# First block of the last stage: G's first quarter in halves, slot weights turned between other work, output matmuls grouped by terms

## Chip, cores and metric

One core of one Trainium2 chip. The metric is the device time of one execution in microseconds; lower is better. The profile is one execution, its times are counted from the start of its span.

## What is computed

```python
# attention with decay: state = gamma*state + k v^T ; y = scale * q state    (4 batches, 8 heads, 768 steps, 64 wide)
# x: the tokens, N = 3072, D = 512
logits = x @ phi                                   # 32 slots: 8 experts of 4
d = softmax over the tokens;  slot_input = d.T @ x
slot_out[e] = relu(slot_input[e] @ w1[e]) @ w2[e]  # w1: 512 x 1024, w2: 1024 x 512
c = softmax over the slots
x = c @ slot_out                                   # N x 512
h = x @ w_in                                       # 512 x 2048
g = h * sigmoid(1.702 h)
out = g @ w_out                                    # 2048 x 512
```

All of it in float32.

## The kernel before

Attention, logits and slot inputs take the first 129 us, the experts' two layers the time to 160 us. The change is in what follows. There x and h are never made in full: G = slot_out @ w_in (32 x 2048) is made once, and a block of 256 tokens gets h from G and its slot weights c. c is kept turned (cT) and stacked in high and low parts, and G (gst) likewise, so that one matmul in fp32r, the fast float32 form, multiplies both.

The names on the path:

- turn_c(i) (L643) turns 4 of the 24 tiles of c on TensorE; store_cT(i) (L845, ACT) copies them to cT. There are six of them.
- slout, slot_out as the experts leave it in PSUM, is copied by DVE (L1084), turned on TensorE (L656) and copied as sloutT (L1086).
- g_parts(i) (L659) multiplies sloutT with w_in's quarter i, four matmuls into four strips of 32 partitions; store_g_parts(i) (ACT) copies them to gpart; g_sum(i) (L673) adds the four strips by one matmul with a stacked identity; store_g_high(i) (ACT) writes the high part of G's quarter and stack_g(i) (L1093, DVE) subtracts it to get the low part, which is g_stored.
- hidden(n) (L681), two matmuls, makes h for step n (256 of the 2048 columns of h, 256 tokens) in bank 0. gate(n) (L873, ACT) makes z = g, high(n) (ACT, L794) its high part ghi, low(n) (L1120, DVE) its low part glo.
- w_out comes in eight tiles wraw[p]; split_weights(p) makes whi on ACT and wlo (L1099) on DVE.
- plain_step(n) (L707) adds, for two token tiles j and two 128-row pieces k, ghi x whi, ghi x wlo and glo x whi: 12 matmuls of 512 columns, tile by tile. Steps 0 to 7 are the first block of 256 tokens, three blocks are plain, the other nine run as products of seven (product_step, L734).

In block 0 the steps carry G's quarters 2 and 3 between the first and the second token tile, and hidden(n + 2). Everything is in one order per engine, written out by hand; semaphores join the engines. The DMA queue of SP takes, after the experts' weights: w_in 0, w_out 0, w_in 1, w_out 1, then w_out 2 and 3, w_in 2, w_out 4 and 5, w_in 3, w_out 6 and 7, the later ones behind waits for buffers.

## Time and profile before

| | us |
|---|---|
| median of 3 runs | 454.2 |
| lowest, highest | 453.93, 455.95 |
| profiled execution | 454.63 |
| its span | 452.5 |
| TensorE busy | 434.1 |
| 160 to 171 us: TensorE busy | 8.86 of 11 |
| 171 to 192 us: TensorE busy | 18.91 of 21 |

Times of rows are within the span; 2.1 us of the profiled execution lie outside it. PE is TensorE, PEld its weight loads. A TensorE row tells when matmuls begin and how long they are drawn, which overlaps the next one's start.

### The profile page before, as it was taken

How to read it: one execution, taken by the hardware profiler on the slowest of the kernel's cores; microseconds unless marked ns; L12 is line 12 of the kernel's file. 1: busy time of each engine (PE TensorE's matmuls, PEld its weight loads, DVE VectorE, ACT ScalarE, POOL GpSimd, SP SyncE). 2: the span in 40 equal slices, each digit the busy share in tenths (PEclk: the TensorE clock that was granted, in tenths of full speed). 3: DMA queues.
4: the chain of work that ended last, by engine and by line, in shares of the span. 5: the costliest groups of instructions: out<-in, count | busy, mean ns of one | idle time of the engine just before them, and what ended most of it. 6: DMA issues, size and time to landing. Idle time of an engine off the chain costs nothing.

```text
span 452.5 us, 10279 instructions
## 1 busy us (share of the span) xinstructions
PE 434.1 (96%) x4262; PEld 374.0 (83%) x4262; DVE 234.1 (52%) x433; ACT 216.1 (48%) x423; POOL 197.3 (44%) x268
## 2 busy tenths in 40 slices
PE   7799998999899997999999999999999999999996
PEld 6588787888753345688888999999999999999995
DVE  1335545555272025457675647474646474746463
ACT  1143333343313057566565655555565656565651
POOL 1644444444010000000002877777777767686860
PEclk8999999999999999999999999999999999999999
DMA  8989999999899996001010101010101010101011
GB/s 293 382 338 378 426 348 418 419 402 419 310 412 419 419 411 266 0 1 46 1 47 1 48 0 48 1 49 0 49 1 48 0 48 2 48 1 46 2 48 46
DMA packets 14477, 75.15 MB, mean 166 GB/s; under 512 B 1888, under 2 KB 2016, under 8 KB 7136
## 3 DMA queue, kind: packets, MB, share of 16 engines
q1 hardware_dynamic: 14288, 74.26, 41.3%
q8 instruction: 34, 0.56, 0.5%
q10 hardware_dynamic: 144, 0.25, 0.2%
q14 instruction: 11, 0.09, 0.1%
HBM read 68.21 MB, written 6.29 MB: 165 GB/s over the span
## 4 chain that ended last, share of the span: by engine, by line
PE 89%; DMA 5%; ACT 3%; DVE 2%; issue 1%; SPq 0%; DVEq 0%
PE bank L734 40%; PE bank L707 14%; PE bank L681 5%; PE bank L447 5%; PE bank L475 5%; DMA ring<-in_qkv_dram 4%; PE bank L609 3%; PE bank L638 3%; PE bank L500 3%; PE bank L461 2%; PE bank L490 2%; PE bank L509 2%; DMA dmask<-in_decay_dram 1%; PE bank L572 1%; PE bank L520 1%; PE bank L515 1%
## 5 line engine op out<-in xcount | busy, mean ns | idle before, releaser
L873 ACT ACTIVATE z<-bank 128x512 f32<-128x512 f32 x96 | 57.4, 598 | 102.1 <-PE bank L681 102.1
L428 POOL TENSOR_TENSOR z<-z 128x128 f32<-128x128 f32 x72 | 37.8, 525 | 147.9 <-ACT z L873 147.1
L794 ACT ACTIVATE ghi<-z 128x512 fp32r<-128x512 f32 (+1 forms) x168 | 90.0, 578 | 3.6 <-POOL z L433 2.6
L734 PE MATMUL bank<-wthi,glo 128*128 128x256 f32 x288 | 81.5, 283 | 0.0
L734 PE MATMUL bank<-wtlo,ghi 128*128 128x256 f32 x288 | 81.5, 283 | 0.0
L734 PE MATMUL bank<-wthi,ghi 128*128 128x256 f32 x288 | 81.5, 283 | 0.0
L1127 DVE TENSOR_TENSOR glo<-z,ghi 128x384 fp32r<-128x384 f32 x72 | 42.8, 595 | 70.6 <-POOL z L433 70.6
L430 POOL TENSOR_TENSOR z<-z 128x256 f32<-128x256 f32 x72 | 76.8, 1067 | 5.6
L734 PE MATMUL bank<-whi,ghi 128*128 128x256 f32 x216 | 61.1, 283 | 0.0
L734 PE MATMUL bank<-wlo,ghi 128*128 128x256 f32 x216 | 61.1, 283 | 0.0
L734 PE MATMUL bank<-whi,glo 128*128 128x256 f32 x216 | 61.1, 283 | 0.0
L1132 DVE TENSOR_TENSOR glo<-z,ghi 128x512 fp32r<-128x512 f32 x72 | 53.4, 742 | 13.0 <-ACT ghi L794 12.9
L734 PEld LDWEIGHTS bank<-wtlo,ghi 128*128 128x128 f32 x288 | 55.3, 192 | 0.0
L734 PEld LDWEIGHTS bank<-wthi,glo 128*128 128x128 f32 x288 | 55.3, 192 | 0.0
L734 PEld LDWEIGHTS bank<-wthi,ghi 128*128 128x128 f32 x288 | 55.3, 192 | 0.0
L964 DVE TENSOR_TENSOR probs<-bank,dmask 128x512 f32<-128x512 f32 x48 | 30.9, 686 | 37.4 <-PE bank L447 30.1
L408 POOL TENSOR_TENSOR qd<-ring,qtab 128x512 f32<-128x512 f32 x20 | 25.4, 1271 | 55.2 <-PE bank L475 42.0
L681 PE MATMUL bank<-cT,gst 128*128 128x256 f32 x192 | 40.1, 291 | 1.6 <-DVE gst L1093 1.6
L734 PEld LDWEIGHTS bank<-wlo,ghi 128*128 128x128 f32 x216 | 41.5, 192 | 0.0
L734 PEld LDWEIGHTS bank<-whi,glo 128*128 128x128 f32 x216 | 41.5, 192 | 0.0
L734 PEld LDWEIGHTS bank<-whi,ghi 128*128 128x128 f32 x216 | 41.5, 192 | 0.0
L707 PE MATMUL bank<-whi,ghi 128*128 128x512 f32 x96 | 38.0, 395 | 2.5 <-ACT whi L794 1.3
(128 smaller groups left out, 717.1 us busy)
## 6 DMA issues: line engine op xcount, KB each, us to landing
ring<-in_qkv_dram SPq DMA_DIRECT2D x23, 1024.0 KB, 8.3
w1a<-in_w_dram SPq DMA_DIRECT2D x16, 1024.0 KB, 9.8
w<-in_w_dram SPq DMA_DIRECT2D x14, 1024.0 KB, 8.4
out_dram<-ot SPq DMA_DIRECT2D x24, 256.0 KB, 2.0
win<-in_w_in_dram SPq DMA_DIRECT2D x4, 1024.0 KB, 14.4
wraw<-in_w_out_dram SPq DMA_DIRECT2D x8, 512.0 KB, 15.5
w<-in_w_dram SPq DMA_DIRECT2D x4, 512.0 KB, 8.9
ring<-in_qkv_dram SPq DMA_DIRECT2D x2, 512.0 KB, 6.0
```

Of the source, the lines that this page charges most:

```text
L408: nc.gpsimd.tensor_tensor(qd[:, g % 2], qT, qtab[:], ALU.mult).then_inc(qd_ready, 1)
L428: nc.gpsimd.tensor_tensor(a[:, 4, :], a[:, 0, :], a[:, 2, :], ALU.add).then_inc(s1_ready, 1)
L430: nc.gpsimd.tensor_tensor(a[:, 5:7, :], a[:, 0:8:4, :], a[:, 1:2, :].broadcast_to([P, 2, P]), ALU.subtract).then_inc(s2_ready, 1)
L447: last = pe.matmul(heads(j)[:, p, :], kT[64 * j:64 * j + 64, p, :], qT[64 * j:64 * j + 64, p, :], start=True, stop=True)
L681: last = pe.matmul(bank[:, 0, TB * j:TB * j + TB], gst[:, at_f:at_f + P], cT[:, TB * t:TB * t + TB], start=True, stop=True)
L707: last = pe.matmul(bank[:, 1 + s + j, :], left, right, start=(f == 0 and k == 0 and i == 0), stop=(f == HP - 1 and k == 1 and i == 2))
L734: last = pe.matmul(to, left, right, start=(opens and f == 0 and i == 0), stop=(f == HP - 1 and i == 2), skip_group_check=True)
L794: return nc.scalar.activation(dst, src, ACT.Copy)
L873: nc.scalar.activation(z[n % 4][:, 0:4, :].rearrange("p a t -> p (a t)"), bank[:, 0, :], ACT.Gelu_apprx_sigmoid).then_inc(gated, 1)
L964: nc.vector.tensor_tensor(probs[:, g % 2, j], heads(j), dmask[:, j], ALU.mult).then_inc(probs_ready, 1)
L1127: nc.vector.tensor_tensor(glo[n % 4][:, 1:4, :], z[n % 4][:, 1:4, :], ghi[n % 4][:, 0:3, :].bitcast(F32), ALU.subtract).then_inc(glo_a, 1)
L1132: nc.vector.tensor_tensor(glo[n % 4][:, 4:8, :], z[n % 4][:, 4:8, :], ghi[n % 4][:, 3:7, :].bitcast(F32), ALU.subtract).then_inc(glo_b, 1)
```

## The change

G's first quarter goes in two halves of 256 columns (parts, copy, sum, high, low), the parts' copies split between ACT and DVE; the later quarters' parts are copied by DVE. hidden(0) waits for both halves. Gate, high and low of step 0 go in halves too, each feeding two of four matmuls. whi of w_out 0 is made by DVE, and whi(n + 1) by ACT in step n. turn_c(0) moves ahead of the last turn_half, in the experts' stage; cT 1, 2 and 5 are copied by DVE, slout by ACT. Block 0 gets its own step, first_step: all four ghi x whi, then the four glo x whi, then the four ghi x wlo, with waits of their own ahead of each, and G's matmuls and hidden(n) between. g_sum(1) moves into step 0. w_in 1 is loaded ahead of w_out 0. No arithmetic is added or removed.

```diff
             load_win(0)
+            load_win(1)
             load_wout(0)
-            load_win(1)
             load_wout(1)
...
-            sp.wait_ge(gpart_done, 1)
+            sp.wait_ge(gpart0_done, 2)
...
+            def turn_c(i):
+                if i == 3:
+                    pe.wait_ge(cT_dve, 1)
+                if i == 4:
+                    pe.wait_ge(cT_dve, 2)
+                if i == 5:
+                    pe.wait_ge(cT_stored, 2)
+                to = bank[:, (2, 5, 4, 5, 4, 5)[i], :]
+                for n in range(4):
+                    last = pe.transpose(to[:, P * n:P * n + P], cst[:, 4 * i + n, :], ident)
+                last.then_inc(cT_done, 1)
...
+            for g in range(4):
+                first_half(g)
                 if g > 0:
                     turn_half(g - 1)
+            pe.wait_ge(c_stacked, 1)
+            turn_c(0)
+            turn_half(3)
...
             def g_parts(i):
                 pe.wait_ge(win_in[i], 16)
-                to = bank[:, (2, 7, 4, 6)[i], :]
-                if i > 1:
-                    pe.wait_ge(gpart_stored, i)
+                if i == 0:
+                    pe.wait_ge(cT_stored, 1)
+                    for j, k in product(range(2), range(KT)):
+                        last = pe.matmul(bank[32 * k:32 * k + 32, 2 + j, 0:HD], sloutT[:, k, :],
+                                         wins[0][:, k, HD * j:HD * j + HD], start=True, stop=True)
+                        if k == KT - 1:
+                            last.then_inc(gpart0_done, 1)
+                    return
+                to = bank[:, (3, 4, 6)[i - 1], :]
+                if i == 2:
+                    pe.wait_ge(cT_stored, 3)
+                if i == 3:
+                    pe.wait_ge(g_stored, 3)
                 for k in range(KT):
...
+            def g_sum_halves():
+                for j in range(2):
+                    r = slice(HD * j, HD * j + HD)
+                    pe.wait_ge((gpart0_low, gpart_stored)[j], 1)
+                    pe.matmul(bank[:, 6 + j, 0:HD], i44, gpart[:, r], start=True, stop=True).then_inc(g_done, 1)
...
+            def first_step(n):
+                a, b = ghi[n % 4], glo[n % 4]
+                def terms(i):
+                    for m in range(4):
+                        j, k = (m % 2, m // 2) if n == 0 else (m // 2, m % 2)
+                        if n == 0 and m == 0 and i == 0:
+                            pe.wait_ge(whi0_ready, 1)
+                            pe.wait_ge(ghi0_low, 1)
+                        if n == 0 and m == 2 and i == 0:
+                            pe.wait_ge(ghi_a, 1)
+                        if n == 0 and m == 0 and i == 1:
+                            pe.wait_ge(glo0_low, 1)
+                        if n == 0 and m == 2 and i == 1:
+                            pe.wait_ge(glo_a, 1)
+                        left = (a, b, a)[i][:, j + 2 * k, :]
+                        right = (whi, whi, wlo)[i][n][0][:, 2 * k:2 * k + 2, :].rearrange("p a d -> p (a d)")
+                        last = pe.matmul(bank[:, 1 + j, :], left, right, start=(n == 0 and i == 0 and k == 0),
+                                         stop=(n == HP - 1 and i == 2 and k == 1))
+                        if n == HP - 1 and i == 2 and k == 1:
+                            last.then_inc(out_done, 1)
+                if n in (2, 3, 5):
+                    if n > 2:
+                        pe.wait_ge(g_stored, 4 if n == 3 else 5)
+                    hidden(n + 1)
+                if n == 6:
+                    hidden(8)
+                if n == 7:
+                    hidden(9)
+                if n > 0:
+                    pe.wait_ge(whi_ready, n)
+                    pe.wait_ge(ghi_a, n + 1)
+                terms(0)
+                if n == 0:
+                    g_sum(1)
+                if n == 1:
+                    pe.wait_ge(g_stored, 3)
+                    hidden(2)
+                if n == 2:
+                    g_sum(2)
+                if n == 3:
+                    g_parts(3)
+                if n == 4:
+                    g_sum(3)
+                if n > 0:
+                    pe.wait_ge(glo_a, n + 1)
+                terms(1)
+                if n == 1:
+                    g_parts(2)
+                if n == 3:
+                    hidden(5)
+                if n == 5:
+                    hidden(7)
+                pe.wait_ge(wlo_ready, n + 1)
+                terms(2)
...
-                    if j == 0 and n == 0:
-                        g_parts(2)
-                    if j == 0 and n in (1, 3):
-                        g_sum(2 + n // 2)
-                    if j == 0 and n < HP:
-                        if n in (2, 4):
-                            pe.wait_ge(g_stored, n // 2 + 2)
-                        if n in (0,):
-                            pe.wait_ge(g_stored, 2)
-                        hidden(n + 2)
-                    if j == 0 and n == 2:
-                        g_parts(3)
...
             g_parts(0)
             turn_c(3)
-            g_sum(0)
-            g_parts(1)
+            g_sum_halves()
             turn_c(4)
-            pe.wait_ge(g_stored, 1)
+            pe.wait_ge(g_stored, 2)
             hidden(0)
             turn_c(5)
-            g_sum(1)
+            g_parts(1)
             hidden(1)
-            pe.wait_ge(cT_stored, TILES // 4)
-            for n in range(FIRST):
+            for n in range(HP):
+                first_step(n)
+            for n in range(HP, FIRST):
...
+            def store_g_high_half(j):
+                act.wait_ge(g_done, j + 1)
+                r = slice(HD * j, HD * j + HD)
+                copy(gst[:, r], bank[:, 6 + j, 0:HD]).then_inc(g_high, 1)
+            def gate_half(j):
+                r = slice(2 * j, 2 * j + 2)
+                act.wait_ge(h2_done, 1)
+                nc.scalar.activation(z[0][:, r, :].rearrange("p a t -> p (a t)"), bank[:, 0, HD * j:HD * j + HD],
+                                     ACT.Gelu_apprx_sigmoid).then_inc((gated0_low, gated)[j], 1)
+                act.wait_ge((gated0_low, gated)[j], 1)
+                copy(ghi[0][:, r, :], z[0][:, r, :]).then_inc((ghi0_low, ghi_a)[j], 1)
...
-            for i in range(3):
-                store_cT(i)
-            store_g_parts(0)
+            store_cT(0)
+            act.wait_ge(w2_done, E)
+            copy(slout[:], bank[:, 6, :]).then_inc(slout_stored, 1)
+            act.wait_ge(gpart0_done, 1)
+            copy(gpart[:, 0:HD], bank[:, 2, 0:HD]).then_inc(gpart0_low, 1)
+            store_g_high_half(0)
+            store_g_high_half(1)
             store_cT(3)
-            act.wait_ge(w2_done, E)
-            split_weights(0)
-            store_g_high(0)
-            store_g_parts(1)
             for n in range(FIRST):
                 t, f = divmod(n, HP)
-                gate(n)
-                high(n)
                 if n == 0:
+                    gate_half(0)
+                    gate_half(1)
+                else:
+                    gate(n)
+                    high(n)
+                if n in (1, 3, 5):
+                    store_g_high((n + 1) // 2)
+                if n == 1:
                     store_cT(4)
-                    store_g_high(1)
-                    store_cT(5)
-                if 0 < n < HP:
-                    split_weights(n)
-                if n == 1:
-                    store_g_parts(2)
-                if n == 2:
-                    store_g_high(2)
-                if n == 4:
-                    store_g_parts(3)
-                if n == 5:
-                    store_g_high(3)
+                if n < HP - 1:
+                    split_weights(n + 1)
...
-            dve.wait_ge(w2_done, E)
-            nc.vector.tensor_copy(slout[:], bank[:, 6, :]).then_inc(slout_stored, 1)
+            def store_cT(i):
+                dve.wait_ge(cT_done, i + 1)
+                nc.vector.tensor_copy(cT[:, 512 * i:512 * i + 512], bank[:, (2, 5, 4, 5, 4, 5)[i], :]).then_inc(cT_dve, 1)
+            store_cT(1)
             dve.wait_ge(sloutT_done, 1)
             nc.vector.tensor_copy(sloutT[:].rearrange("p k s -> p (k s)"), bank[:, 7, 0:P]).then_inc(sloutT_stored, 1)
+            def store_g_parts(i):
+                dve.wait_ge(gpart_done, i)
+                dve.wait_ge(g_done, i + 1)
+                nc.vector.tensor_copy(gpart[:], bank[:, (3, 4, 6)[i - 1], :]).then_inc(gpart_stored, 1)
             def stack_g(i):
...
+            store_cT(2)
+            dve.wait_ge(gpart0_done, 2)
+            nc.vector.tensor_copy(gpart[:, HD:D], bank[:, 3, 0:HD]).then_inc(gpart_stored, 1)
+            dve.wait_ge(wout_in[0], 16)
+            nc.vector.tensor_copy(whi[0][0][:], wraw[0][:]).then_inc(whi0_ready, 1)
+            stack_g_half(0)
+            stack_g_half(1)
             split_weights(0)
-            stack_g(0)
-            for n in range(FIRST):
+            low_half(0)
+            low_half(1)
+            store_g_parts(1)
+            store_cT(5)
+            for n in range(1, FIRST):
                 t, f = divmod(n, HP)
                 low(n)
-                if n == 0:
-                    stack_g(1)
-                if n == 2:
-                    stack_g(2)
-                if n == 5:
-                    stack_g(3)
-                if 0 < n < HP:
+                if n in (1, 3, 5):
+                    stack_g((n + 1) // 2)
+                if n in (2, 4):
+                    store_g_parts(n // 2 + 1)
+                if n < HP:
                     split_weights(n)
                 if t > 0 and f == 2:
```

Before the first output matmul, TensorE's order was, from slot output's turn (L656) on:

```order
L656 MATMUL bank<-small,slout 128x32 x3
L648 MATMUL bank<-small,cst 128x128 [waits cT_stored]
L648 MATMUL bank<-small,cst 128x128 x3
L666 MATMUL bank<-win_102,sloutT 32x512 [waits win_in0,sloutT_stored]
L666 MATMUL bank<-win_102,sloutT 32x512 x3
L648 MATMUL bank<-small,cst 128x128 [waits cT_stored]
L648 MATMUL bank<-small,cst 128x128 x3
L673 MATMUL bank<-gpart,small 128x512 [waits gpart_stored]
L666 MATMUL bank<-win_103,sloutT 32x512 [waits win_in1]
L666 MATMUL bank<-win_103,sloutT 32x512 x3
L648 MATMUL bank<-small,cst 128x128 [waits cT_stored]
L648 MATMUL bank<-small,cst 128x128 x3
```

Now, from G's first parts (L677) to hidden(0) (L712):

```order
L677 MATMUL bank<-win_102,sloutT 32x256 [waits cT_stored,win_in0,sloutT_stored]
L677 MATMUL bank<-win_102,sloutT 32x256 x7
L643 MATMUL bank<-small,cst 128x128 [waits cT_dve]
L643 MATMUL bank<-small,cst 128x128 x3
L704 MATMUL bank<-gpart,small 128x256 [waits gpart0_low]
L704 MATMUL bank<-gpart,small 128x256 [waits gpart_stored]
L643 MATMUL bank<-small,cst 128x128 [waits cT_dve]
L643 MATMUL bank<-small,cst 128x128 x3
L712 MATMUL bank<-cT,gst 128x256 [waits g_stored]
```

The second quarter's parts, which stood ahead of hidden(0), now follow it, and two half sums stand for one. On DVE, from the copy of sloutT to the low part of step 0's gate, stood before:

```order
L1086 COPY sloutT<-bank 128x128 [waits sloutT_done]
L1099 TENSOR_TENSOR wlo_137<-wraw_105,whi_121 128x1024 [waits whi_ready]
L1093 TENSOR_TENSOR gst<-bank,gst 64x512 [waits g_high]
L1120 TENSOR_TENSOR glo_157<-z_153,ghi_161 128x512 [waits ghi_a]
L1093 TENSOR_TENSOR gst<-bank,gst 64x512 [waits g_high]
```

and now:

```order
L1167 COPY sloutT<-bank 128x128 [waits sloutT_done]
L1163 CAST cT<-bank 128x512 [waits cT_done]
L1269 COPY gpart<-bank 128x256 [waits gpart0_done]
L1271 CAST whi_121<-wraw_105 128x1024 [waits wout_in0]
L1187 TENSOR_TENSOR gst<-bank,gst 64x256 [waits g_high] x2
L1193 TENSOR_TENSOR wlo_137<-wraw_105,whi_121 128x1024 [waits whi0_ready]
L1220 TENSOR_TENSOR glo_157<-z_153,ghi_161 128x256 [waits ghi0_low]
L1220 TENSOR_TENSOR glo_157<-z_153,ghi_161 128x256 [waits ghi_a]
L1172 COPY gpart<-bank 128x512 [waits g_done,gpart_done]
L1163 CAST cT<-bank 128x512 [waits cT_done]
```

G's subtraction now stands ahead of wlo, but behind a cast that waits for w_out's tile. The third place is TensorE in step 0, which began so:

```order
L681 MATMUL bank<-cT,gst 128x256 [waits gated]
L681 MATMUL bank<-cT,gst 128x256
L707 MATMUL bank<-whi_121,ghi_161 128x512 [waits wlo_ready,whi_ready,glo_a,ghi_a,cT_stored]
L707 MATMUL bank<-wlo_137,ghi_161 128x512
L707 MATMUL bank<-whi_121,glo_157 128x512
```

and begins now:

```order
L712 MATMUL bank<-cT,gst 128x256 [waits gated]
L712 MATMUL bank<-cT,gst 128x256
L734 MATMUL bank<-whi_121,ghi_161 128x512 [waits ghi0_low,whi0_ready]
L734 MATMUL bank<-whi_121,ghi_161 128x512
L734 MATMUL bank<-whi_121,ghi_161 128x512 [waits ghi_a]
L734 MATMUL bank<-whi_121,ghi_161 128x512
L697 MATMUL bank<-gpart,small 128x512 [waits gpart_stored]
L734 MATMUL bank<-whi_121,glo_157 128x512 [waits glo0_low]
```

The first output matmul asks for whi and half of ghi alone, and g_sum(1) stands behind the first term.

## Rows read from the trace of the kernel before

**Rows 1.** The page, part 1: busy us of each engine.

```profile
PE 434.1 (96%) x4262; PEld 374.0 (83%) x4262; DVE 234.1 (52%) x433; ACT 216.1 (48%) x423; POOL 197.3 (44%) x268
```

**Rows 2.** The page, part 5: a group; busy, mean ns | idle before, releaser.

```profile
L707 PE MATMUL bank<-whi,ghi 128*128 128x512 f32 x96 | 38.0, 395 | 2.5 <-ACT whi L794 1.3 <-ACT cT L794 1.3
```

**Rows 3.** Stretches: us; busy PE, PEld, DVE, ACT, POOL; PEclk, DMA, GB/s.

```profile
160.00:171.00 11.00, 8.86 (x60) 4.97 (x56) 4.07 (x6) 7.56 (x14) 0.00 (x0) 1.00 1.02 413
171.00:192.00 21.00, 18.91 (x87) 12.84 (x88) 10.77 (x13) 13.11 (x20) 0.00 (x0) 1.00 0.29 118
```

**Rows 4.** Timeline of TensorE: start, us, instruction, [idle before <-releaser].

```profile
144.76 0.66 PE L621 MATMUL bank<-small,hs 128*128 128x128 f32 x4
145.64 0.66 PE L621 MATMUL bank<-small,hs 128*128 128x128 f32 x4 [0.22 <-ACT hs L840]
...
160.09 1.09 PE L648 MATMUL bank<-small,cst 128*128 128x128 f32 x8
161.02 1.03 PE L656 MATMUL bank<-small,slout 128*128 128x32 f32 x8
...
162.46 1.06 PE L666 MATMUL bank<-win,sloutT 128*32 128x512 f32 x8
163.45 0.66 PE L648 MATMUL bank<-small,cst 128*128 128x128 f32 x4
...
167.72 0.51 PE L681 MATMUL bank<-cT,gst 128*128 128x256 f32 x2 [0.78 <-DVE gst L1093]
168.07 0.60 PE L648 MATMUL bank<-small,cst 128*128 128x128 f32 x4
...
171.04 0.50 PE L707 MATMUL bank<-whi,ghi 128*128 128x512 f32 x1 [1.27 <-ACT cT L794]
```

**Rows 5.** Timeline of TensorE in the first block and at its end.

```profile
180.62 0.47 PE L707 MATMUL bank<-whi,ghi 128*128 128x512 f32 x1 [1.27 <-ACT whi L794]
180.93 0.39 PE L707 MATMUL bank<-wlo,ghi 128*128 128x512 f32 x1
...
191.05 0.51 PE L681 MATMUL bank<-cT,gst 128*128 128x256 f32 x2 [0.78 <-DVE gst L1093]
...
201.74 0.40 PE L681 MATMUL bank<-cT,gst 128*128 128x256 f32 x2
```

**Rows 6.** Timelines of DVE (first two) and ACT: copies, gate, weights' low part.

```profile
160.23 0.69 DVE L1084 COPY slout<-bank 128x512 f32<-128x512 f32 x1 [13.48 <-PE bank L638]
...
179.14 1.23 DVE L1099 TENSOR_TENSOR wlo<-wraw,whi 128x1024 fp32r<-128x1024 f32 x1
...
163.59 0.60 ACT L794 ACTIVATE gpart<-bank 128x512 f32<-128x512 f32 x1 [0.43 <-PE bank L666]
...
168.27 0.60 ACT L873 ACTIVATE z<-bank 128x512 f32<-128x512 f32 x1 [1.25 <-PE bank L681]
168.90 0.63 ACT L794 ACTIVATE ghi<-z 128x512 fp32r<-128x512 f32 x1
```

**Rows 7.** The chain that ended last, in order of time: start, us, what.

```profile
176.88 0.87 PE bank L673 x2
...
194.56 2.75 PE bank L707 x12
```

**Rows 8.** Groups by form, and DVE's timeline for the cast.

```profile
L794 ACT ACTIVATE ghi<-z 128x384 fp32r<-128x384 f32 x72 | 37.0, 513 | 0.0
L794 ACT ACTIVATE c<-bank 128x256 f32<-128x256 f32 x18 | 6.8, 379 | 5.7 <-PE bank L734 5.7
L1149 DVE TENSOR_TENSOR u<-bank,c 128x256 f32<-128x256 f32 x9 | 3.7, 409 | 0.0
...
134.51 0.56 DVE L1068 CAST cst<-cn 128x768 fp32r<-128x768 f32 x1
```

**Rows 9.** SP's load of w_in's second quarter, the queue's third: start, us to landing.

```profile
L351 SPq DMA_DIRECT2D win<-in_w_in_dram x1: 432/432/432, 145.7 to 145.7; - x1
...
DMA to landing us min/median/max: 18.9/18.9/18.9
```

More of the change, by code:

```diff
@@ L230, in build @@
         gpart_done = sem("gpart_done")
+        gpart0_done = sem("gpart0_done")
+        gpart0_low = sem("gpart0_low")
         gpart_stored = sem("gpart_stored")
@@ L625, in _ @@
             pe.wait_ge(slinT_stored, 1)
-            for g in range(5):
-                if g < 4:
-                    first_half(g)
+            def turn_c(i):
[11 more added lines that the diff above has]
+                first_half(g)
                 if g > 0:
                     turn_half(g - 1)
+            pe.wait_ge(c_stacked, 1)
+            turn_c(0)
+            turn_half(3)
             for e in range(E):
@@ L641, in _ @@
                 last.then_inc(w2_done, 1)
-            def turn_c(i):
-                if i >= 2:
-                    pe.wait_ge(cT_stored, i - 1)
-                for n in range(4):
-                    last = pe.transpose(bank[:, 4 + i % 2, P * n:P * n + P], cst[:, 4 * i + n, :], ident)
-                last.then_inc(cT_done, 1)
-            pe.wait_ge(c_stacked, 1)
-            turn_c(0)
             turn_c(1)
@@ L670, in g_sum @@
             def g_sum(i):
+                if i == 2:
+                    pe.wait_ge(cT_dve, 3)
                 pe.wait_ge(gpart_stored, i + 1)
-                pe.matmul(bank[:, (3, 6, 5, 7)[i], :], i44, gpart[:], start=True, stop=True).then_inc(g_done, 1)
+                pe.matmul(bank[:, (7, 5, 7)[i - 1], :], i44, gpart[:], start=True, stop=True).then_inc(g_done, 1)
+            def g_sum_halves():
[3 more added lines that the diff above has]
+                    pe.matmul(bank[:, 6 + j, 0:HD], i44, gpart[:, r], start=True, stop=True).then_inc(g_done, 1)
             def hidden(n):
@@ L1091, in stack_g, with stack_g_half @@
                 low = gst[64:128, at_n:at_n + 512]
-                dve.wait_ge(g_high, i + 1)
-                nc.vector.tensor_tensor(low, bank[64:128, (3, 6, 5, 7)[i], :], low.bitcast(F32),
+                dve.wait_ge(g_high, i + 2)
+                nc.vector.tensor_tensor(low, bank[64:128, (7, 5, 7)[i - 1], :], low.bitcast(F32),
+                                        ALU.subtract).then_inc(g_stored, 1)
+            def stack_g_half(j):
+                r = slice(HD * j, HD * j + HD)
+                low = gst[64:128, r]
+                dve.wait_ge(g_high, j + 1)
+                nc.vector.tensor_tensor(low, bank[64:128, 6 + j, 0:HD], low.bitcast(F32),
                                         ALU.subtract).then_inc(g_stored, 1)
             def split_weights(p):
-                dve.wait_ge(whi_ready, p + 1)
+                dve.wait_ge(whi_ready if p > 0 else whi0_ready, max(p, 1))
                 nc.vector.tensor_tensor(wlo[p][0][:], wraw[p][:], whi[p][0][:].bitcast(F32),
@@ L1121, in low, with low_half @@
                                         ALU.subtract).then_inc(glo_a, 1)
+            def low_half(j):
+                r = slice(2 * j, 2 * j + 2)
+                dve.wait_ge((ghi0_low, ghi_a)[j], 1)
+                nc.vector.tensor_tensor(glo[0][:, r, :], z[0][:, r, :], ghi[0][:, r, :].bitcast(F32),
+                                        ALU.subtract).then_inc((glo0_low, glo_a)[j], 1)
             def low_a(n):
```

21 lines of the change are left out of this document (9 added, 12 removed).

## Prediction, made before the changed kernel ran

> **What bounds the kernel now.** Read the page's first part before anything else: TensorE is busy for 434.1 us, 96% of the span [rows 1]. So only two things can move the time by more than a trifle: work taken off TensorE, and the places where TensorE stands still. The page's costliest groups and the timeline say where it stands still: the matmuls of L707, the plain blocks', have 2.5 us of idle time ahead of them, put down to ACT [rows 2], and those of L681, the hidden layer's, twice 0.78 us, by DVE's G [rows 4, 5]. The third view, the stretches, puts those stalls around the last stage's start: from 160 to 171 us TensorE is busy 8.86 of 11.00 us, from 171 to 192 us 18.91 of 21.00 us, with the clock granted at 1.00 (2.4 GHz) in both, and the DMA engines full in the first (413 GB/s) [rows 3]. The timeline of TensorE then gives the marks that I work from [rows 4]: slot weights and slot output turned at 160.09 and 161.02, G's first parts at 162.46, the first hidden matmul (L681) at 167.72, the first output matmul (L707) at 171.04. In the first block itself there are two more stalls, before 180.62 and before 191.05, and the block ends where the hidden matmuls of its successor start, at 201.74 [rows 5]. From there on TensorE never waits, so what is gained by 201.74 is kept to the end.
>
> **The change, part by part.** I follow the same marks through the new order.
>
> Slot weights. turn_c(0) now stands between turn_half(2) and turn_half(3). Two turns took 0.93 us (160.09 to 161.02), so one is 0.46 us. turn_half(2) starts at 144.76 and issues for as long, to 145.22; turn_half(3) could start only at 145.64, when ACT had hs ready [rows 4]. The 0.42 us hole takes the 0.46 us turn: cost 0.04 at most, and I take none. It frees nothing by itself, because the next mark hangs on slout: DVE copied it from 160.23 in 0.69 us [rows 6]; ACT does the same 128x512 copy from PSUM in 0.60 us [rows 6]. Mark 161.02 becomes 160.93, and G's first parts go from 162.46 to 162.37. The bound is 0 gain here; nothing stands ahead of it on ACT but cT(0), turned 15 us earlier.
>
> G's first quarter. Before, 5.26 us lie between 162.46 and 167.72 [rows 4]: parts, copy and sum of the whole quarter, whi and wlo of block 0 on ACT and DVE ahead of G's high and low parts. After: the second half's parts are out as late as the whole was, 1.13 us after their start (162.46 to ACT's 163.59), so at 163.50; DVE copies 256 columns in about 0.42 us (409 ns, [rows 8]), to 163.92. TensorE sums the halves in 0.43 us each (half of 0.87, [rows 7]) after turn_c(3), to about 164.9; ACT's half copies take 0.38 us each [rows 8], to 165.3. DVE meanwhile has whi of block 0: it must wait for that weight tile, which is now third in the queue. The third, before, was the second w_in tile, which lands at 145.73 + 18.9 = 164.6 [rows 9]; wout's tile should land then, since the bytes ahead of it are the same. The cast of 1024 columns on DVE has no row; 768 columns took 0.56 us [rows 8], which is the lower end, 0.75 in proportion the upper; 256 columns took 409 ns on DVE, so it is not in proportion, and I take 0.7. That gives 165.3, just when ACT's halves are there. The two half subtractions then take 0.42 us and, overlapped, 0.35 more: 166.07, and TensorE's first hidden matmul starts at 166.1 for 167.72. Gain 1.6 us, between 1.5 and 1.7 by the ends of the cast.
>
> A rule speaks against the halves. The rows show 128x256 on ACT from PSUM at 379 ns beside 0.60 us for 128x512 [rows 6, 8], so two halves cost 0.16 us more than the whole. The Trainium skill, "VectorE: DVE Perf Modes", section on the TRN2 errata, says that ScalarE and VectorE pay a fixed latency per instruction and advises operands of 512 elements and more. An estimate from the ScalarE figures of this page of the Trainium skill is 0.36 us (PSUM) and 0.40 us (SBUF) for 256 columns; gate and high part in halves would then take 1.5 us in series, 0.3 us more than whole. It agrees with the row on the size; what it leaves to the trace is who waits for the whole, below.
>
> From the first hidden matmul to the first output matmul. Before, 3.32 us: ACT did gate (0.61), high part (0.63), then cT, G and cT copies, and L707 waited for the last cT [rows 4, 6]. After, ACT starts 0.55 us behind the hidden matmul (167.72 to 168.27), at 166.65, and does 0.38 + 0.40 + 0.38 + 0.40 us (0.40 down from 513 ns at 384 columns and 0.63 us at 512, [rows 6, 8]); both gates are done at 167.75, the second high half at 168.2. TensorE does turn_c(5) and the second quarter's parts meanwhile: 166.1 + 0.35 + 0.44 + 1.0 = 167.9; so ACT is hidden, the second hidden pair takes 0.34, and the first output matmul starts at 168.24 instead of 171.04. Its operands (first high half at 167.45, whi0 at 165.3) are there. Start of the block: 2.8 us earlier.
>
> The block itself. Before it lasted 171.04 to 201.74, 30.70 us. Its two stalls are shown as 1.27 and 0.78 us. A matmul is drawn 0.39 us long, but twelve in a row take 2.75 us, 0.23 us each [rows 5, 7]; so 0.16 us more stand still each time: 1.43 and 0.94 us. The first is put down to ACT's whi, but that was the next step's; step 2 asks for its wlo too, which DVE made at 179.14 to 180.37 [rows 6], behind G's third quarter. Now wlo is asked for last, after eight matmuls, and whi a step ahead. The second waited for G's last quarter, now summed in step 4 and needed in step 5. What comes in: the second quarter's sum (0.87 us), before outside, and a short wait ahead of it. Its parts are out at 168.0, but DVE copies them behind low_half(1) (ghi at 168.2 + 0.42) in 0.69 us, 169.3; TensorE arrives at 168.24 + 0.08 + 4 x 0.23 = 169.24: about 0.1 us. Block: 30.70 - 1.43 - 0.94 + 0.87 + 0.1 = 29.3 us, so it ends at 197.5 instead of 201.74, **4.2 us earlier**. What is late next: walking ACT and DVE through the steps, G's third and last quarters are stored some 0.3 us before TensorE asks (179.7 for 180.0, 187.6 for 187.9); everything else has 0.5 us or more. DVE takes over some 5 us of copies and has about 21 us of work in the 29 us, ACT about 20. I allow up to 0.9 us for three margins missed by 0.3.
>
> On SP the second w_in load only passes the first w_out load; w_in's fourth load is released by the second half's parts at 163.5, as before. POOL is untouched.
>
> **Sum.** Span 452.5 - 4.2 = 448.3; around it lie 454.63 - 452.5 = 2.1 us: 450.4 for the profiled execution, which stood 0.4 above the median of 454.2. Forecast 450.0 us.
>
> **Rivals.** First, waits that are no longer free. The block's steps now carry some 20 more wait points between terms. After a real wait the second matmul follows 0.31 us behind the first instead of 0.23 (180.62 to 180.93, [rows 5]). If satisfied waits cost about that too, 20 x 0.1 = 2.0 us come back: 452.0. Against it: before, the start of each step has such waits and keeps the 0.23 spacing. Second, part of the gain lost to ACT and DVE margins and a slower cast together: 0.9 + 0.1 us, 451.0, inside the forecast's range.
>
> Third, the one that ends slower: whi of block 0 stands on DVE ahead of G's subtraction, and waits for a transfer. Before, that tile was second in the queue and nothing critical stood behind it. Each microsecond that it lands after 164.6 moves 166.1, and with it the end. The win is gone from 168.8 on. At 413 GB/s [rows 3] the three 0.5 MB tiles behind it are 3.8 us and the next 1 MB tile 2.5; if it landed only with these, the time would be 450.0 + 6.3 = 456.3 us. The row against it is the third transfer's own landing [rows 9], which fits its place in the queue. The Trainium skill, "DMA: Bandwidth & Descriptors", section on queues, rings and completion order, says that descriptors are consumed in ring order but completion isn't FIFO per issuing engine, by which a landing behind its successors is possible. The landing read here shows none.
>
> That the change does not do what it says: the halves could bring nothing where TensorE waits for both (it does, for two increments of g_stored), so that only the reordering counts. It is in the sum: the halves' worth is mostly the shortened chain of copies.
>
> **How the numbers follow.** A comparison of this kernel can tell about 0.5%, 2.3 us, from no change. Forecast with its bounds (449.0 to 451.5): 0.80. Better than that, if cast and margins all fall well: 0.04. Waits not free, 452.0: 0.07, half on either side of 451.9. The tile late by one or two places, 451.3 to 452.6: 0.07, likewise. The slow case, 456.3: 0.02. So faster 0.89, same 0.09, slower 0.02; the range 449.0 to 452.0 leaves out the better case, the slow one and half of two others, under 2 in 10.
>
> **What would show it.** In the profile after: the first hidden matmul near 166.1, the first output matmul near 168.2, the hidden pair that opens the second block near 197.5, no TensorE idle group by ACT whi or cT, at most 0.3 us each by DVE gst, and DVE's cast near 0.7 us directly after 164.6. It is wrong if the cast starts late, if matmul spacing at terms' borders is above 0.23, or if a new stall shows in the steps with G's quarters.

## The result and the profile after

| | before | changed |
|---|---|---|
| median of 20 runs | 455.55 us | 452.44 us |
| lowest, highest | 453.2, 458.31 | 450.14, 456.55 |
| profiled execution, its span | 454.63, 452.5 | 452.1, 449.9 |

The ratio is 0.9938, with a 95% interval of 0.9917 to 0.996: faster by 0.62%, 2.8 us by the ratio (the two medians as they stand differ by 3.1). The forecast was 4.2 us less, 450.0 us, with a range from 449.0 to 452.0; the time lies 0.4 us above that range.

The page of the changed kernel, first part (busy time and share of the span), the chain that ended last by engine, and the one group of matmuls in the last stage with more than 0.1 us of idle time ahead of it:

```profile
PE 435.0 (97%) x4272; PEld 376.0 (84%) x4272; DVE 238.7 (53%) x442; ACT 213.2 (47%) x420; POOL 197.3 (44%) x268
...
PE 87%; DMA 10%; DVE 1%; issue 0%; SPq 0%; ACT 0%; DVEq 0%
...
L712 PE MATMUL bank<-cT,gst 128*128 128x256 f32 x192 | 38.9, 284 | 1.4 <-DVE gst L1187 1.4
```

TensorE's work is the same within 0.9 us [rows 1]. The 2.5 us of idle time of the output matmuls, put down to ACT [rows 2], are gone, and so is the stall of 0.78 us at 191.05 [rows 5]; 1.4 us are left, ahead of the first hidden pair, by DVE's G. The two stretches of the changed kernel, where [rows 3] had 8.86 and 18.91 us of busy TensorE:

```profile
160.00:171.00 11.00, 9.39 (x77) 5.65 (x69) 6.46 (x12) 5.04 (x11) 0.00 (x0) 1.00 1.02 412
171.00:192.00 21.00, 21.00 (x97) 14.55 (x98) 13.70 (x17) 14.33 (x22) 0.00 (x0) 1.00 0.34 138
```

The second stretch has no idle TensorE at all. Now TensorE's timeline, the marks that answer to [rows 4, 5]: start, duration, operation and the idle time ahead:

```profile
160.93 0.66 PE L643 MATMUL bank<-small,cst 128*128 128x128 f32 x4
161.71 1.08 PE L668 MATMUL bank<-small,slout 128*128 128x32 f32 x8
...
163.19 1.07 PE L677 MATMUL bank<-win,sloutT 128*32 128x256 f32 x16
...
167.59 0.51 PE L712 MATMUL bank<-cT,gst 128*128 128x256 f32 x2 [1.44 <-DVE gst L1187]
...
169.80 1.09 PE L734 MATMUL bank<-whi,ghi 128*128 128x512 f32 x4
...
179.13 1.02 PE L697 MATMUL bank<-gpart,small 128*128 128x512 f32 x2
...
199.15 0.40 PE L712 MATMUL bank<-cT,gst 128*128 128x256 f32 x2
```

From 199.15 to the end of the span are 250.75 us; from 201.74 of before, 250.76. The hidden pair of these two rows opens the second block of 256 tokens. So whatever is gained up to it is kept, as forecast, and nothing is gained later. T0 is from here on the time of TensorE's first turn behind the experts (160.09 before, 160.93 here). Marks are given as distances from T0, because T0 itself differs from execution to execution, from 159.58 to 163.62 us among all that follow, and of what stands ahead of it the change moves only turn_c(0). The forecast's marks are its times less the 160.09 of before; "second block" is the hidden pair that opens it:

| | first hidden pair | first output matmul | second block |
|---|---|---|---|
| before | +7.63 | +10.95 | +41.65 |
| forecast | +6.0 | +8.15 | +37.4 |
| changed | +6.66 | +8.87 | +38.22 |

Of 3.43 us gained, 0.97 lie ahead of the first hidden pair (forecast 1.6), 1.11 up to the first output matmul (1.2), 1.35 in the block (1.4).

The first hidden pair is 0.65 us later than forecast. What it waited for is told by the changed kernel's chain of waits (start, duration, what), and by DVE's and ACT's groups around it (busy time, mean ns of one, idle time ahead):

```profile
146.57 19.45 DMA wraw<-in_w_out_dram
166.02 0.02 issue
166.05 0.69 DVE whi L1271
166.74 0.03 issue
166.77 0.78 DVE gst L1187 x2
167.55 0.04 issue
167.59 0.51 PE bank L712 x2
```

```profile
L1187 DVE TENSOR_TENSOR gst<-bank,gst 64x256 fp32r<-64x256 f32 x2 | 0.8, 424 | 0.0
L868 ACT ACTIVATE gst<-bank 128x256 fp32r<-128x256 f32 x2 | 0.8, 384 | 1.1 <-PE bank L704 1.0
...
L1271 DVE CAST whi<-wraw 128x1024 fp32r<-128x1024 f32 x1 | 0.7, 693 | 1.3 <-DMA wraw<-in_w_out_dram 1.3
```

The cast took 0.69 us (0.7 was taken), the halves 0.38 on ACT, 0.42 on DVE. But the tile had landed only when the cast began, at 166.05 and not at 164.6, and DVE stood still for 1.3 us with both halves of G's subtraction queued behind the cast.

### The profile page after: what moved, and what is told of

It is laid out like the page before. It is cut to its first block, busy times and chain, and to the rows that moved or that the text cites. A ratio compares the mean times of both kernels' runs of the same rounds, so it can differ in the third digit from the quotient of the medians.

```text
span 449.9 us, 10297 instructions
## 1 busy us (share of the span) xinstructions
PE 435.0 (97%) x4272; PEld 376.0 (84%) x4272; DVE 238.7 (53%) x442; ACT 213.2 (47%) x420; POOL 197.3 (44%) x268
## 4 chain that ended last, share of the span: by engine, by line
PE 87%; DMA 10%; DVE 1%; issue 0%; SPq 0%; ACT 0%; DVEq 0%
PE bank L808 40%; PE bank L793 10%; DMA ring<-in_qkv_dram 6%; PE bank L712 5%; PE bank L734 5%; PE bank L454 5%; PE bank L482 5%; DMA wraw<-in_w_out_dram 4%; PE bank L616 3%; PE bank L507 3%; PE bank L468 3%; PE bank L516 2%; PE bank L497 2%; PE bank L579 1%; PE bank L527 1%; PE bank L522 1%
## 5 line engine op out<-in xcount | busy, mean ns | idle before, releaser
L435 POOL TENSOR_TENSOR z<-z 128x128 f32<-128x128 f32 x72 | 37.8, 525 | 144.5 <-ACT z L954 143.7
L868 ACT ACTIVATE ghi<-z 128x512 fp32r<-128x512 f32 (+2 forms) x169 | 90.3, 577 | 3.6 <-POOL z L440 2.6
L712 PE MATMUL bank<-cT,gst 128*128 128x256 f32 x192 | 38.9, 284 | 1.4 <-DVE gst L1187 1.4
L440 POOL TENSOR_TENSOR z<-z 128x128 f32<-128x128 f32 x72 | 34.1, 474 | 5.6
```

What stands on the lines that cost most here:

```text
L435: nc.gpsimd.tensor_tensor(a[:, 4, :], a[:, 0, :], a[:, 2, :], ALU.add).then_inc(s1_ready, 1)
L440: nc.gpsimd.tensor_tensor(a[:, 7, :], a[:, 3, :], a[:, 6, :], ALU.subtract).then_inc(s4_ready, 1)
L712: last = pe.matmul(bank[:, 0, TB * j:TB * j + TB], gst[:, at_f:at_f + P], cT[:, TB * t:TB * t + TB], start=True, stop=True)
L868: return nc.scalar.activation(dst, src, ACT.Copy)
```

## The experiments

Every kernel's time is given with its ratio to the kernel before on its own chip; one thousandth is 0.46 us. Medians come from different chips, so kernels are compared by their ratios, whose intervals are wide, and by their marks from T0, each read from one profiled execution.

**Theory A**: the first hidden pair hangs on w_out 0's landing, through the cast that stands ahead of G's subtractions on DVE. **Rival**: it hangs on the chain of halves (parts, copies, sums, high parts), and the landing only falls together with it.

**1. The subtractions ahead of the cast**, on the changed kernel:

```diff
-            dve.wait_ge(wout_in[0], 16)
-            nc.vector.tensor_copy(whi[0][0][:], wraw[0][:]).then_inc(whi0_ready, 1)
             stack_g_half(0)
             stack_g_half(1)
+            dve.wait_ge(wout_in[0], 16)
+            nc.vector.tensor_copy(whi[0][0][:], wraw[0][:]).then_inc(whi0_ready, 1)
```

> The changed kernel with DVE's two G subtractions ahead of its cast of whi 0. Marks are counted from the slot-weight turn behind the experts' last matmul (160.93 in the changed kernel's profile, where hidden(0) starts at +6.66, the first output matmul at +8.87, the second block at +38.2). Theory A (the cast, which waits for the w_out tile, holds G's low part): hidden(0) at about +5.7, right behind ACT's second high half and one subtraction, and the second block at about +37.3, so 0.9 us less in all. Rival B (hidden(0) is held by ACT's halves or the sums, the tile's landing only coincides): +6.66 stays, no change in time.

T0, the first hidden pair and the pair that opens the second block:

```profile
161.37 0.66 PE L643 MATMUL bank<-small,cst 128*128 128x128 f32 x4
...
167.09 0.51 PE L712 MATMUL bank<-cT,gst 128*128 128x256 f32 x2 [0.50 <-DVE gst L1187]
...
198.69 0.40 PE L712 MATMUL bank<-cT,gst 128*128 128x256 f32 x2
```

Measured: hidden pair +5.72, first output matmul +7.93, second block +37.32; median 450.85 us, ratio 0.9907 (0.9872 to 0.9943).

**2. The old order of loads**: w_out 0 second in the queue, w_in 1 third, the DVE order as changed.

```diff
             load_win(0)
-            load_win(1)
             load_wout(0)
+            load_win(1)
```

> The changed kernel with the load order of before: w_out 0 ahead of w_in 1. Theory A: the tile of w_out lands some 2.5 us earlier (1 MB at 410 GB/s), DVE casts right behind its copy of the parts, and hidden(0) moves to about +5.7 as in the run beside it; w_in 1 lands 1.3 us later, at about +5.1, before its parts are wanted (+6.6): 0.9 us less in all. Rival B: no change. Rival C (w_in 1 was needed early): the second quarter's parts start late and the first output matmul falls behind +8.87.

Measured: hidden pair +5.73, second block +37.26; median 451.66 us, 0.9912 (0.988 to 0.9943). One edit takes the cast out of the way, the other brings the tile earlier; all that they share is the wait for the landing, and both bring 0.9 us at the second block: theory A is shown, the rival is out.

**3. The kernel before, with two lines of DVE swapped**: wlo of step 2 ahead of G's third quarter. It is to tell which operand the stall ahead of 180.62 [rows 5] waited for; the profile's label gave it to ACT's whi.

```diff
-                if n == 2:
-                    stack_g(2)
                 if 0 < n < HP:
                     split_weights(n)
+                if n == 2:
+                    stack_g(2)
```

> The kernel before, with one swap: in step 2 DVE makes wlo 2 ahead of G's third quarter's low part. Theory (the stall of 1.27 us before step 2 is wlo's, not ACT's whi as the profile says): the stall goes, and nothing else, so 1.3 to 1.4 us less than before, 0.3%. Rival (it is ACT's whi, behind gate and G): the stall and the time stay.

The output matmuls with whi and ghi of this kernel from 171 to 202 us, where [rows 2] had 1.3 us by whi and 1.3 by cT, then DVE's rows of that step, then T0 and the pair that opens the second block:

```profile
L707 PE MATMUL bank<-whi,ghi 128*128 128x512 f32 x35 | 13.9, 398 | 1.3 <-ACT cT L794 1.3
```

```profile
176.72 1.23 DVE L1099 TENSOR_TENSOR wlo<-wraw,whi 128x1024 fp32r<-128x1024 f32 x1 [0.26 <-ACT whi L794]
178.63 0.69 DVE L1093 TENSOR_TENSOR gst<-bank,gst 64x512 fp32r<-64x512 f32 x1 [0.69 <-ACT gst L794]
```

```profile
160.31 1.09 PE L648 MATMUL bank<-small,cst 128*128 128x128 f32 x8
...
200.37 0.40 PE L681 MATMUL bank<-cT,gst 128*128 128x256 f32 x2
```

The stall put down to whi is gone though ACT's order is the same. Second block +40.06, 1.59 us earlier than before (1.43 was forecast for this stall; where the other 0.16 come from is open); median 453.61 us, 0.9962 (0.9929 to 0.9994). The prediction's reading, that it was wlo, is shown.

**4. The changed kernel with all of a step's waits at its start again.**

```diff
                 if n > 0:
                     pe.wait_ge(whi_ready, n)
                     pe.wait_ge(ghi_a, n + 1)
+                    pe.wait_ge(glo_a, n + 1)
+                    pe.wait_ge(wlo_ready, n + 1)
...
-                if n > 0:
-                    pe.wait_ge(glo_a, n + 1)
...
-                pe.wait_ge(wlo_ready, n + 1)
+                if n == 0:
+                    pe.wait_ge(wlo_ready, 1)
```

> The changed kernel, where steps 1 to 7 wait for glo and wlo ahead of their first matmul instead of ahead of the term that uses them; order of matmuls unchanged. Theory (the terms' order is worth what it lets wlo be late): stalls of 0.8 to 0.95 us ahead of steps 1, 3 and 5, by DVE's wlo, 2.0 to 2.7 us more in all. Rival (ACT and DVE are ahead of TensorE anyway, the order of terms is worth nothing): at most 0.3 us more.

TensorE's waits in the steps and ahead of the first hidden pair in that kernel (us in total, times, longest):

```profile
PE bank L734 <- DVE wlo L1194: 3.0, 4, 0.9
PE bank L712 <- DVE gst L1188: 1.6, 1, 1.6
```

Second block +42.25, 4.0 us later than in the changed kernel, where 2.0 to 2.7 were expected from three stalls. There are four (ahead of steps 1, 2, 3 and 5), drawn as 3.0 us in all; 0.13 more come from a later first hidden pair, and the 0.9 left are some 0.2 for each stall that the rows don't draw. Median 455.74 us, 1.0007 (0.9975 to 1.0039), no faster than the kernel before. In this order of the work, asking for each operand only at the matmuls that need it is worth the whole gain.

**5. w_out 0 one place later in the queue**, behind w_out 1.

```diff
-            load_wout(0)
             load_wout(1)
+            load_wout(0)
```

> The changed kernel with w_out 0 loaded one place later, behind w_out 1. Theory A (the changed kernel's hidden(0) hangs on that tile's landing, one cast and two half subtractions ahead of it): 0.5 MB at 410 GB/s is 1.3 us, so hidden(0) at about +7.9 from the turn behind the experts (changed kernel +6.66), the second block at about +39.4 (+38.2), 1.2 us more. Rival B: unchanged, since the tile came long before it was needed.

DVE's cast and TensorE's hidden pair there, where T0 is 163.62:

```profile
170.12 0.69 DVE L1271 CAST whi<-wraw 128x1024 fp32r<-128x1024 f32 x1 [2.67 <-DMA wraw<-in_w_out_dram]
...
171.66 0.51 PE L712 MATMUL bank<-cT,gst 128*128 128x256 f32 x2 [2.82 <-DVE gst L1187]
```

Hidden pair +8.04, second block +39.62: 1.4 us late for 0.5 MB more ahead, and the stall is 1.4 us longer. In this kernel each microsecond that the tile is late is passed on whole to the end of the block. Median 454.95 us, 0.9965 (0.9936 to 0.9994).

**6. Experiment 1, with the first hidden pair waiting for G's first half alone.**

```diff
-            pe.wait_ge(g_stored, 2)
+            pe.wait_ge(g_stored, 1)
             hidden(0)
...
+            pe.wait_ge(g_stored, 2)
             hidden(1)
```

> DVE's G subtractions ahead of the cast of whi 0, and hidden(0), which reads only G's first 256 columns, waits for the first half alone; hidden(1) waits for both. If what is left ahead of hidden(0) is the second half's subtraction: hidden(0) at about +5.3 (with the swap alone +5.72), first output matmul +7.5 (+7.93), second block +36.9 (+37.3): 0.4 us less than the swap alone, and the fastest version. Rival (ACT's cT 3 and gate take the place of the wait): the hidden matmul moves, the output matmul does not, no gain.

Hidden pair +5.29, first output matmul +7.67 (0.26 earlier than in experiment 1), but second block +37.34 against +37.32: nothing is kept. Two rows show who took over: the weight load of the next turn waits for ACT's cT, and the sum of G's second quarter for DVE's copy of the parts:

```profile
167.84 0.42 PEld L643 LDWEIGHTS bank<-small,cst 128*128 128x128 f32 x4 [0.16 <-ACT cT L869]
...
171.19 1.12 PE L697 MATMUL bank<-gpart,small 128*128 128x512 f32 x2 [0.35 <-DVE gpart L1173]
```

Median 452.14 us, 0.9901 (0.9865 to 0.9936).

**7. Are the halves worth what two instructions cost more than one?** Three kernels: G's first quarter whole in the changed kernel, the same on experiment 1, and gate, high and low part of step 0 whole on experiment 1. G whole also means one copy of the parts on ACT instead of one half each on ACT and DVE.

```diff
-                    for j, k in product(range(2), range(KT)):
-                        last = pe.matmul(bank[32 * k:32 * k + 32, 2 + j, 0:HD], sloutT[:, k, :],
-                                         wins[0][:, k, HD * j:HD * j + HD], start=True, stop=True)
+                    for k in range(KT):
+                        last = pe.matmul(bank[32 * k:32 * k + 32, 2, :], sloutT[:, k, :],
+                                         wins[0][:, k, :], start=True, stop=True)
```

(copy, sum, high part and subtraction whole likewise)

> The changed kernel with G's first quarter whole again: four matmuls of 512 columns, one copy on ACT, one sum, one high part, one low part; order of the queues unchanged, whi 0's cast ahead of the low part. Theory A (in the changed kernel the tile's landing covers the chain of G's parts): hidden(0) at +6.5 to +6.8, time as the changed kernel within 0.2 us; the halves bring nothing there. Rival (the halves shorten the chain): +7.3 or later, 0.7 us more.

> As the run with G's first quarter whole, with the low part ahead of the cast of whi 0. Theory A: the landing is off the chain, so now the halves' worth shows: parts out at +3.4, copy +4.0, sum +5.0, high part +5.7, low part +6.4, hidden(0) at about +6.5 against +5.72 with halves; 0.8 us more than the swap with halves. Rival (halving costs what it gives, by the fixed part of each instruction): +5.7 to +5.9.

```diff
-                    gate_half(0)
-                    gate_half(1)
+                    gate(0)
+                    high(0)
...
-            low_half(0)
-            low_half(1)
+            low(0)
```

> The changed kernel with G's subtractions ahead of the cast on DVE (the earlier experiment with hidden(0) at +5.72 us from TensorE's turn behind the experts, the second block's first hidden pair at +37.32), and gate, high and low part of step 0 whole again. Theory: the gate's halves save nothing, as TensorE is busy with the turn and the second quarter's parts until about +7.6 us, and ACT's whole gate (0.61 us) and high part (0.63 us) end near +7.5: first output matmul at +7.9 as with halves, second block at +37.3, the time equal or 0.1 us less. Rival: the halves are needed, since the four first matmuls ask for both halves only two by two; then the first output matmul comes 0.2 to 0.4 us later and the second block at +37.6.

| | hidden pair | first output | second block | median us, ratio |
|---|---|---|---|---|
| changed | +6.66 | +8.87 | +38.22 | 452.44, 0.9938 (0.9917 to 0.996) |
| G whole in it | +6.71 | +8.91 | +38.26 | 452.78, 0.9918 (0.9889 to 0.9946) |
| experiment 1 | +5.72 | +7.93 | +37.32 | 450.85, 0.9907 (0.9872 to 0.9943) |
| G whole in it | +6.59 | +8.80 | +38.20 | 452.77, 0.9923 (0.9893 to 0.9952) |
| gate whole in it | +5.72 | +7.93 | +37.24 | 450.59, 0.9894 (0.9849 to 0.994) |

T0 and the first hidden pair of the kernel with G whole on experiment 1:

```profile
159.58 0.66 PE L643 MATMUL bank<-small,cst 128*128 128x128 f32 x4
...
166.17 0.50 PE L709 MATMUL bank<-cT,gst 128*128 128x256 f32 x2 [0.98 <-DVE gst L1266]
```

G's halves bring nothing in the changed kernel (0.04 us), since there the tile lands later than either chain is done, and 0.88 us where the landing is off the chain. The gate's halves bring nothing there either: TensorE is still at G's second quarter's parts. Rows of the kernel with the gate whole, ACT's and then TensorE's:

```profile
165.97 0.60 ACT L950 ACTIVATE z<-bank 128x512 f32<-128x512 f32 x1 [0.57 <-PE bank L712]
166.60 0.63 ACT L864 ACTIVATE ghi<-z 128x512 fp32r<-128x512 f32 x1
```

```profile
166.30 1.06 PE L688 MATMUL bank<-win,sloutT 128*32 128x512 f32 x8
167.29 0.51 PE L712 MATMUL bank<-cT,gst 128*128 128x256 f32 x2
167.64 1.10 PE L730 MATMUL bank<-whi,ghi 128*128 128x512 f32 x4
```

The whole high part is ready at 167.23, TensorE asks at 167.64. The Trainium skill, "VectorE: DVE Perf Modes", section on the TRN2 errata, advises against operands under 512 elements. For the gate that advice agrees with the marks by 0.08 us at most, which is within what marks of one kernel differ by; for G's quarter, where three engines wait for each other in turn, halves were 0.88 us faster.

**8. turn_c(0) behind the experts again**, on experiment 1 (ACT copies slout first, then cT).

```diff
-            turn_c(0)
             turn_half(3)
...
+            turn_c(0)
             turn_c(1)
```

> The same earlier experiment with turn_c(0) back behind the experts, ahead of turn_c(1); ACT copies slout first and cT(0) then. Theory (the prediction's step): the turn only filled a hole ahead of the last turn_half, and what decides behind the experts is slout's copy; two turns end at +0.93 us, when slout is copied, instead of one at +0.46: slot output turned at about +0.93 against +0.78, hidden(0) at +5.8 to +5.9 against +5.72, the second block at +37.4 to +37.5. Rival: the turn was worth its whole 0.46 us: hidden(0) at +6.2, the second block at +37.8.

Hidden pair +5.76, second block +37.35 (+5.72 and +37.32 with the turn moved); median 451.71 us, 0.991 (0.9873 to 0.9947). The move is worth 0.03 us behind T0: slout's copy hides the turn. Ahead of T0 it costs nothing either: from the last but one turn_half to the first matmul of the second expert layer TensorE took 1.46 us before (144.76 to 146.22) and 1.47 us with the turn in between (145.59 to 147.06).

**9. Both cures, and the changed kernel again, on one chip.**

```diff
             load_win(0)
-            load_win(1)
             load_wout(0)
+            load_win(1)
...
-            dve.wait_ge(wout_in[0], 16)
-            nc.vector.tensor_copy(whi[0][0][:], wraw[0][:]).then_inc(whi0_ready, 1)
             stack_g_half(0)
             stack_g_half(1)
+            dve.wait_ge(wout_in[0], 16)
+            nc.vector.tensor_copy(whi[0][0][:], wraw[0][:]).then_inc(whi0_ready, 1)
```

> Both cures of w_out 0's landing at once: G's subtractions ahead of the cast on DVE, and w_out 0 loaded ahead of w_in 1 again. Theory: one cure is enough, the second finds nothing left: marks as with one (hidden(0) at +5.7, second block at +37.3). On one chip with the changed kernel itself it should be 0.9 us faster than that, about 0.2 per cent: ratio to the kernel before about 0.992 where the changed kernel has 0.994. Rival: with the tile early, the second quarter's weights (w_in 1, now third) hold g_parts(1), by its landing near +5.2 us no earlier than TensorE asks at +6.2: then the same marks too, unless it lands late, with an idle time at g_parts(1).

> The changed kernel itself beside the one with both cures, on the same chip. If the position of the transfers against TensorE differs from execution to execution, the tile w_out 0 lands anywhere between +4.5 and +5.2 us from TensorE's turn behind the experts (it landed at +5.12), hidden(0) starts 1.54 us behind it, at +6.0 to +6.7, and the second block at +37.5 to +38.3. If the landing is fixed by its place in the queue, it is +5.1 again.

Both cures: +5.72 and +37.32, as with one; median 452.51 us, 0.9922 (0.9897 to 0.9948). The changed kernel again: +6.78 and +38.30; median 451.75 us, 0.9917 (0.9888 to 0.9946). The 0.98 us between their marks is not seen in their medians, whose intervals are 2.3 and 2.6 us wide. The cures are shown as 0.9 us less behind T0, and no version is shown faster than the changed kernel as a whole.

**What fixes the landing.** The second profile of the changed kernel shows what the landing hangs on. The weight load of the experts' last matmuls, which read the last tile of w2, then DVE's cast, T0 being 161.15:

```profile
160.15 0.16 PEld L660 LDWEIGHTS bank<-w,hT_high 128*32 128x32 f32 x8 [1.18 <-DMA w<-in_w_dram]
```

```profile
166.38 0.69 DVE L1271 CAST whi<-wraw 128x1024 fp32r<-128x1024 f32 x1 [1.41 <-DMA wraw<-in_w_out_dram]
```

TensorE waited for the last w2 tile until 160.15, finished 1.0 us later, and w_out 0, whose end is 2.5 MB behind that tile in the same queue, was there 6.23 us after it: +5.23. That is 421 GB/s, and the queue moved 421 GB/s from 150 to 160 us and 408 from there to 166.4. The first 2.5 MB behind the w2 tiles had landed, from T0, at (time of issue and time to landing, the latter given to 0.1 us):

| weight load's idle time ahead of the last w2 matmuls | executions | landing |
|---|---|---|
| 0.58 to 1.52 us, put down to w's transfer | 9 (the changed kernel twice, experiments 2, 4, 5, 6, two of 7, 8) | +5.14 to +5.26 |
| 0.30 to 0.37, as between any two groups | 5 (before, experiments 1, 3, one of 7, both cures) | +4.43 to +4.84 |

Where TensorE waits for the last w2 tile, T0 and the landing hang on the same stream, and their distance is fixed by bytes; where TensorE is later than the stream, the distance shrinks. This is read from fourteen executions; no run forced it, so it is the best reading and not shown by an edit.

## Why the prediction was right and wrong

- **Bound and place**: right. The gain is all between T0 and the second block, the rest takes 250.75 against 250.76 us.
- **Slot weights moved, cost and gain none**: right (0.03 us, experiment 8). The slot output's turn comes 0.78 us behind T0, where 0.84 was forecast, and the hole in the experts' stage took turn_c(0) for 0.01 us.
- **G's first quarter: wrong, and the step is "wout's tile should land then, since the bytes ahead of it are the same"**. The bytes were the same, but 164.6 is 4.54 us behind TensorE's turn only in an execution in which TensorE had not waited for w2. In the changed kernel the landing was at +5.12 and +5.23 (the starts of the cast), so this term of the sum gave 0.97 us instead of 1.6. The prediction named the sign itself: wrong if the cast starts late. With the landing at +5.2, the prediction's own steps (cast 0.7, subtractions 0.77) give +6.7, which is what was measured. The cast, the halves and their prices were right; that the halves' worth is in the gain was not, since in the changed kernel G's halves bring nothing. A landing time had been carried over as if it were fixed from the span's start, though it moves against TensorE's work.
- **First hidden pair to first output matmul**: 2.21 us, forecast 2.14, 3.32 before. It is also 2.21 with the gate whole (experiment 7), so the gate's halves have no part in it; what is left are the copies moved off ACT, the second quarter's parts behind the first hidden pair and the shorter list of waits, which no run took apart. (The prediction's "both gates are done at 167.75" adds up to 167.81; nothing hangs on it.)
- **The block**: 29.35 us, forecast 29.3; both old stalls gone, no margin missed. The two thin margins of 0.3 us came out at 0.31 each: G's third quarter is stored at 181.52 for 181.83, the last at 189.60 for 189.91. That the first stall was wlo and not whi is shown by experiment 3; that the second went because G's last quarter is summed a step earlier is read from the rows, no run tested it.
- **Rivals**: waits between terms are free when satisfied: the four wlo matmuls from 172.82 to the next at 173.75 take 0.93 us, 0.23 each. The third rival, the cast of a late tile ahead of DVE's subtraction, had the right mechanism. Its reason, a landing out of turn, and its sizes were wrong: the tile came in its turn and cost 0.65 us, where the prediction had 6.3 us for the slow case and 451.3 to 452.6 us, with a chance of 0.07, for one or two places. That the measured 452.44 lies there, and near the 452.0 of the waits rival, is luck. Landings kept the order of the queue (162.2, 164.8 and 166.05 for its first three tiles), which agrees with "descriptors are consumed in ring order" of the Trainium skill, "DMA: Bandwidth & Descriptors", section on queues, rings and completion order. A completion out of order, of which it warns, no run here shows. "The halves bring nothing" was given no chance of its own; for the changed kernel it holds.
- **The level**: the span was 1.6 us over the forecast's 448.3, 0.77 from the marks and 0.84 from T0, which the prediction took as fixed. The ratio, too, was worse than forecast, 0.9938 against 0.9908: the gain in the marks, 3.43 us, lies within its interval (1.8 to 3.8 us), the forecast's 4.2 outside. That the median of before is 454.2 us in 3 runs and 455.55 in 20 moves the level, not the ratio. The late landing alone would have left the time inside the range (450.0 + 0.65); it is outside because T0, whose shift has no shown cause, and the level of before came on top.

Left open: whether T0 itself is moved by the change. It was 160.09 and 160.31 in the two executions of the kernel before and of experiment 3, 159.58 to 162.37 in eleven of the changed kernel and its variants, and 163.62 in experiment 5, whose edit touches only loads behind the experts' weights.

## What to carry to other kernels

Read a landing as a distance from the engine that will ask for it, and ask whether that engine was itself waiting for the same queue: if it was, the distance followed here from the bytes between, and that is the value to plan with. An instruction that waits for a transfer belongs behind the critical work of its engine, if its result is wanted later: here that brings 0.9 us at the marks and costs nothing. Operands that one matmul of a group needs should be asked for at that matmul. An idle time put down to one of several awaited semaphores is settled by moving the other.

## What was not expected of the hardware

T0 ranged over 2.8 us among thirteen executions of nearly the same program, 4.0 us with experiment 5's, while the queue was full (DMA share 1.02 in the stretch above). That is more than the effect of most edits tried here. Marks taken from T0 repeated within 0.12 us for the changed kernel's two executions, and the second block within 0.11 us for the six kernels that end near +37.3. A stall of TensorE costs some 0.2 us more than its row draws: four waits drawn as 3.0 us put the second block 3.9 us back, once the later hidden pair (0.13) is taken off. Waits that are already satisfied cost nothing that the rows show: with waits between every four matmuls of 512 columns, each still took 0.23 us.
